# Low parts of the channel layers on GpSimd instead of VectorE, and a new order at the seam

## The edit

Four things change. (1) From unit 1 on, `weight_low`, `second_low` and `data_low` run on GpSimd instead of VectorE, with its semaphores `a_lo`, `w2_lo`, `xc_lo`; `a_low`, `w2_low` and `xc_low` go. (2) In the loop over units VectorE makes the weight sums before `hidden_low(n, 0)`, the data sums one unit earlier, and the `add_rest` steps stand at other places; ScalarE makes `second_high` right behind `hidden_high(n, 0)` and the data's high parts later in the unit but one unit earlier. (3) In the epilogue the `b` products run together, and P2 to P6 behind them; the steps of ScalarE and VectorE follow, with the transposes `ut0` to `ut3` ahead of most of unit 0's additions. (4) SyncE loads the weights of unit 2 and the second weights of unit 1 in the loop, behind the stores and row stores of the last batch, not ahead of them.

```diff
--- before.py
+++ after.py
@@ -67,7 +67,7 @@
         "V7 V8 b21 v2 + b31 v3 + v4 + u00 + u10 + u20 + u30 + u01 + u11 + u21 + u31 +").split()
     EPILOGUE_PE = (
         "g00 + g10 + g20 + g30 + g01 + g11 + g21 + g31 + y00 + y10 + y20 + y30 + y01 + t0 t1 y11 + y21 + y31 + a0 "
-        "t2 t3 a1 t4 a2 a3 a4 P0 P1 b00 P2 b10 P3 b20 P4 b30 b01 P5 b11 P6 b21 b31").split()
+        "t2 t3 a1 t4 a2 a3 a4 P0 P1 b00 b10 b20 b30 b01 b11 b21 b31 P2 P3 P4 P5 P6").split()
     PROLOGUE_ACT = (
         "qe0 qe1 e0 e1 qe2 e2 e3 o0 e4 o1 xh0 qe3 o2 e5 e6 wh0 o3 xh1 ze4 wh1 wh2 o4 e7 o5 e8 xh2 vr0 vr1 wh3 o6 "
         "o7 xh3 uu00 vh0 vr2 uu10 o8 uu20 xh4 vh1 vh2 uu30 wh4 vr3 vr4 wh5 vh3 uu01 vh4 uu11 uu21 uu31").split()
@@ -81,7 +81,7 @@
         "uu20 uu30 uu01 uu11 vh4 uu21 uu31").split()
     EPILOGUE_ACT = (
         "gh00 gh10 gh20 gh30 ae0 gh01 xe0 gh11 yy00 xe1 yy10 yy20 gh21 gh31 xe2 yy30 xe3 yy01 th0 th1 xe4 yy11 "
-        "yy21 xe5 yy31 we0 th2 th3 th4 ae1 xe6 ah0 ah1 pc0 he0 pc1 pc2 he1 he2 he3").split()
+        "yy21 xe5 yy31 we0 th2 th3 th4 ae1 xe6 ah0 ah1 pc0 pc1 pc2 he0 he1 he2 he3").split()
     PROLOGUE_DVE = (
         "ke0 m0 vo1 m1 r0 ke1 ke2 r1 m2 c0 hu0 m3 r2 c1 m4 vo2 r3 c2 m5 ke3 hv0 hv1 hv2 r4 c3 m6 xl0 lv0 hu1 hv3 "
         "c4 r5 r6 lv2 m7 wl0 c5 m8 xl1 vo3 r7 wl1 wl2 c6 xl2 hu2 r8 hu3 c7 vs0 vs1 wl3 vo4 vn0 xl3 c8 vl0 vn1 vs2 "
@@ -99,8 +99,8 @@
         "te30 te01 vn0 vs1 te11 vl0 te21 te31 vn1 ut0 vs2 ut1 vl1 vn2 vs3 vl2 vn3 ut2 ut3 vs4 kt0 vl3 vn4 kt1 vl4").split()
     EPILOGUE_DVE = (
         "sa00 sm00 gl00 sa10 sm10 gl10 sa20 sm20 sa30 gl20 as0 sm30 xs0 gl30 sa01 sa11 sm01 gl01 sm11 sa21 gl11 "
-        "sa31 xs1 sm21 sm31 xs2 gl21 gl31 as1 xs3 tl0 tl1 tl2 tl3 tl4 al0 al1 te00 cs0 te10 dh0 te20 te30 te01 "
-        "cs1 te11 dh1 dh2 cs2 te21 te31 dh3 ut0 ut1 ut2 ut3").split()
+        "sa31 xs1 sm21 sm31 xs2 gl21 gl31 as1 xs3 tl0 tl1 tl2 tl3 tl4 al0 al1 cs0 te00 te10 te20 te30 te01 te11 "
+        "te21 te31 ut0 ut1 ut2 cs1 ut3 cs2 dh0 dh1 dh2 dh3").split()
     PROLOGUE_POOL = (
         "n0 n1 lu0 n2 n3 lv1 n4 lv3 n5 n6 lu1 n7 lu2 n8 lu3 rs0 rs1 rs2 rs3 rs4").split()
     FIRST_POOL = (
@@ -117,7 +117,7 @@
         "pr22 pw23 pr23 lv22 pw24 pr24 lv23 pw25 pw26 pr25 pr26 lv24 pw27 pw28 pr27 pr28 lk30 st10 st11 st12 st13 "
         "lq30 sr10 lv30 sr11 sr12 sr13 lv31 pw30 pw31 pr30 pr31 pw32 pr32 pw33 pr33 lv32 pw34 pr34 lv33 pw35 pw36 "
         "pr35 pr36 lv34 pw37 pw38 pr37 pr38 st20 cx40 st21 sr20 st22 cx41 sr21 st23 sr22 sr23 cx42 ca40 ca41 cx43 "
-        "cw40 cw41 st30 st31 st32 st33 ca42 sr30 sr31 sr32 sr33").split()
+        "cw40 st30 sr30 sr31 sr32 sr33 st31 st32 st33").split()
     SEGMENTS = {"PE": [PROLOGUE_PE, FIRST_PE, LOOP_PE, LOOP_PE, EPILOGUE_PE], "ACT": [PROLOGUE_ACT, FIRST_ACT, LOOP_ACT, LOOP_ACT, EPILOGUE_ACT],
                 "DVE": [PROLOGUE_DVE, FIRST_DVE, LOOP_DVE, LOOP_DVE, EPILOGUE_DVE],
                 "POOL": [PROLOGUE_POOL, FIRST_POOL, LOOP_POOL, LOOP_POOL, EPILOGUE_POOL]}
@@ -347,9 +347,6 @@
         w2_in = [sem(f"w2_in{i}") for i in range(2)]
         w2_hi = sem("w2_hi")
         w2_lo = sem("w2_lo")
-        a_low = sem("a_low")
-        w2_low = sem("w2_low")
-        xc_low = sem("xc_low")
         xc_in = [sem(f"xc_in{i}") for i in range(2)]
         xc_sum = sem("xc_sum")
         xc_hi = sem("xc_hi")
@@ -610,8 +607,6 @@
                     load_data(0, x)
                 elif kind == "ca":
                     sp.wait_ge(*unit_full(("u", B - 1, 31)))
-                    if x == 2:
-                        sp.wait_ge(first_done, 7)
                     load_weights(x)
                 elif kind == "cw":
                     sp.wait_ge(*unit_full(("g", B - 1, 31)))
@@ -636,11 +631,12 @@
                 sp.dma_start(rows_out[at:at + P, :], osb[r % 4]).then_inc(o_stored[r % 4], 16)
 
             for n in range(1, NW + 1):
-                if 2 < n + 1 < NW:
+                if n + 1 < NW:
                     sp.wait_ge(first_done, 7 * n)
                     load_weights(n + 1)
-                if 2 <= n < NW:
-                    sp.wait_ge(second_done, 12 * (n - 1))
+                if n < NW:
+                    if n >= 2:
+                        sp.wait_ge(second_done, 12 * (n - 1))
                     load_second(n)
                 if n == 1:
                     sp.wait_ge(*unit_full(("acc_a", B - 1, KT - 1)))
@@ -749,6 +745,15 @@
                     second_low(x)
                 else:
                     piece_low(kind[1:], b, x)
+
+            for n in range(1, NW):
+                s, i = divmod(n, NI)
+                second_low(n)
+                if n + 1 < NW:
+                    weight_low(n + 1)
+                if s + 1 < NS:
+                    for k in ((), (), (), (0, 1), (2, 3, 4), (5, 6))[i]:
+                        data_low(s + 1, k)
 
         @block.scalar
         def _(act):
@@ -934,19 +939,17 @@
             for n in range(1, NW):
                 s, i = divmod(n, NI)
                 copy_part(n, 0)
-                if s + 1 < NS:
-                    for k in ((), (), (), (0, 1), (2, 3), (4, 5))[i]:
-                        data_high(s + 1, k)
-                if i == 0:
-                    data_high(s, 6)
                 hidden_high(n, 0)
+                second_high(n)
                 copy_part(n, 1)
                 if n + 1 < NW:
                     weight_high(n + 1)
                 copy_part(n, 2)
-                second_high(n)
                 hidden_high(n, 1)
                 hidden_high(n, 2)
+                if s + 1 < NS:
+                    for k in ((), (), (0, 1), (2, 3, 4), (5, 6), ())[i]:
+                        data_high(s + 1, k)
                 hidden_high(n, 3)
 
         @block.vector
@@ -1162,20 +1165,6 @@
                 dve.tensor_tensor(raw[:, 4], raw[:, 3], raw[:, 0], ALU.subtract).then_inc(a_sum, 1)
                 dve.wait_ge(a_sum, 4 * n + 3)
                 dve.tensor_tensor(raw[:, 6], raw[:, 1], raw[:, 4], ALU.subtract).then_inc(a_sum, 1)
-
-            def data_low(s, k):
-                c = SLOT_X[k]
-                dve.wait_ge(xc_hi, 7 * s + k + 1)
-                dve.tensor_tensor(x_at[s % 2][:, c, 1], x_raw[s % 2][:, c, 1], x_at[s % 2][:, c, 0].bitcast(F32), ALU.subtract) \
-                    .then_inc(xc_low, 1)
-
-            def weight_low(n):
-                dve.wait_ge(a_hi, n + 1)
-                dve.tensor_tensor(a_lo_at[n % 2], a_raw[n % 2], a_hi_at[n % 2].bitcast(F32), ALU.subtract).then_inc(a_low, 1)
-
-            def second_low(n):
-                dve.wait_ge(w2_hi, n + 1)
-                dve.tensor_tensor(w2_lo_at[n % 2], w2_raw[n % 2], w2_hi_at[n % 2].bitcast(F32), ALU.subtract).then_inc(w2_low, 1)
 
             def add_part(n, x):
                 dve.wait_ge(part_copied, 3 * n + (1, 3, 2)[x])
@@ -1251,41 +1240,35 @@
                 elif kind[0] == "l":
                     piece_low(kind[1:], b, x)
 
-            for n in range(1, NW):
+            for n in range(1, NW + 1):
                 s, i = divmod(n, NI)
                 r = 6 * (s - 1)
-                if s + 1 < NS:
-                    for k in ((), (), (), (), (0, 1), (2, 3, 4))[i]:
-                        data_low(s + 1, k)
-                if i == 0:
-                    data_low(s, 5)
-                    data_low(s, 6)
-                add_part(n, 0)
-                hidden_low(n, 0)
-                if n + 1 < NW:
-                    weight_sums(n + 1)
-                if s + 1 < NS and i in (2, 3):
-                    data_sum(s + 1, 2 * i - 4)
-                    data_sum(s + 1, 2 * i - 3)
-                if n + 1 < NW:
-                    weight_low(n + 1)
-                add_part(n, 1)
+                if n < NW:
+                    add_part(n, 0)
+                    if n + 1 < NW:
+                        weight_sums(n + 1)
+                    hidden_low(n, 0)
+                if s + 1 < NS and i in (1, 2):
+                    data_sum(s + 1, 2 * i - 2)
+                    data_sum(s + 1, 2 * i - 1)
                 if i == 0:
                     add_rest(r)
+                if n < NW:
+                    add_part(n, 1)
+                if i == 0:
                     add_rest(r + 1)
-                hidden_low(n, 1)
-                hidden_low(n, 2)
+                    add_rest(r + 2)
+                if n < NW:
+                    hidden_low(n, 1)
+                    hidden_low(n, 2)
                 if i == 0:
-                    add_rest(r + 2)
                     add_rest(r + 3)
-                second_low(n)
-                add_part(n, 2)
-                hidden_low(n, 3)
+                    add_rest(r + 4)
+                if n < NW:
+                    add_part(n, 2)
+                    hidden_low(n, 3)
                 if i == 0:
-                    add_rest(r + 4)
                     add_rest(r + 5)
-            for r in range(6 * (NS - 1), 6 * NS):
-                add_rest(r)
 
         @block.tensor
         def _(pe):
```

(16 more changed lines are left out.)

## The program it belongs to

```python
# B, H, S, D = 4, 8, 576, 64; all float32
scores = scale * np.matmul(q, k.transpose(0, 1, 3, 2))       # window of 64 tokens, causal
attn = softmax(np.where(mask, scores, -1e9))
x = np.matmul(attn, v) -> (4, 576, 512)
...
h = np.maximum(x @ w_in, 0.0)                                # 512 -> 1024
u, v = h[..., :512], h[..., 512:]
v_n = (v - mu) / np.sqrt(var + 1e-06)
v_s = np.einsum('ts,bsd->btd', w_spatial, v_n) + b_spatial[None, :, None]
x = (u * v_s) @ w_out                                        # 512 -> 512
...
xt = x.transpose(0, 2, 1)
h = np.maximum(xt @ w_tok1, 0.0) @ w_tok2                    # 576 -> 256 -> 576
u = x + h.transpose(0, 2, 1)
h2 = np.maximum(u @ w_ch1, 0.0) @ w_ch2                      # 512 -> 1536 -> 512
return (u + h2)                                              # (4, 576, 512)
```

## Where the time went without the edit

| | |
|---|---|
| median of 3 runs | 665.37 us (664.94 to 666.71) |
| the profiled execution's own time | 664.94 us |
| its span | 662.3 us |
| PE (TensorE) busy | 641.5 us, 97% |
| PE's weight loads busy | 591.0 us, 89% |
| DVE (VectorE) busy | 433.9 us, 66% |
| ACT (ScalarE) busy | 298.4 us, 45% |
| POOL (GpSimd) busy | 138.0 us, 21% |
| PE's share of the chain that ended last | 90% |
| mean granted TensorE clock | 0.991 of full |

### Profiler output for the unedited kernel

How to read it: one execution, slowest core, us unless ns; L and a number is a source line. 1 busy time by engine, 2 the same in 40 slices (tenths; PEclk the granted TensorE clock), 3 DMA queues, 4 the chain that set the end, 5 groups by cost and what they waited for, 6 DMA issues and landing times.

```text
span 662.3 us, 11538 instructions
## 1 busy us (share of the span) xinstructions
PE 641.5 (97%) x3917; PEld 591.0 (89%) x3917; DVE 433.9 (66%) x1073; ACT 298.4 (45%) x733; POOL 138.0 (21%) x232
## 2 busy tenths in 40 slices
PE   5999999999999999999999999999899999899995
PEld 4898999989999899998999998898788988789884
DVE  4987887577766777756473657667466667555533
ACT  4965457334573344633265335544245444244320
POOL 3551436511243212433019200000000000000000
PEclk9999999999999999999999999999899999899998
DMA  9868144586444863436620562325522322522313
GB/s 208 207 111 191 33 121 133 117 175 114 118 126 112 179 122 97 119 100 158 144 64 0 146 189 63 112 64 175 191 64 64 112 64 88 182 64 64 112 33 143
DMA packets 190872, 77.48 MB, mean 117 GB/s; under 512 B 127328, under 2 KB 177056, under 8 KB 190816
## 3 DMA queue, kind: packets, MB, share of 16 engines
q1 hardware_dynamic: 190816, 76.76, 44.8%
HBM read 55.49 MB, written 21.23 MB: 116 GB/s over the span
## 4 chain that ended last, share of the span: by engine, by line
PE 90%; DMA 3%; DVE 3%; ACT 1%; issue 1%; SPq 1%; POOL 1%; DVEq 0%; POOLq 0%; ACTq 0%
PE ps L1294 66%; PE ps L1395 13%; PE ps L1364 4%; PE ps L1334 4%; DMA early<-u_rows 2%; DMA early<-in_moe_w_spatial_dram 2%; PE ps L1458 1%; DVE front L1198 1%; DVE arena L1174 1%; ACT arena L874 1%; PE ps L1313 0%; DVE arena L1178 0%; PE ps L1383 0%; ACT arena L894 0%; PE ps L1344 0%
## 5 line engine op out<-in xcount | busy, mean ns | idle before, releaser
L1294 PE MATMUL ps<-arena 128*128 128x288 f32 (+3 forms) x2100 | 399.2, 343 | 5.3 <-DVE arena L1178 2.9
L1294 PEld LDWEIGHTS ps<-arena 128*128 128x128 f32 (+1 forms) x2100 | 336.7, 187 | 40.4 <-issue 3.5
L1294 PE MATMUL ps<-att_r,arena 128*128 128x384 f32 x504 | 102.5, 338 | 0.0
L1294 PEld LDWEIGHTS ps<-att_r,arena 128*128 128x128 f32 x504 | 90.9, 189 | 7.1
L1395 PE MATMUL ps<-arena 128*128 128x288 f32 (+1 forms) x560 | 89.6, 316 | 0.0
L1395 PEld LDWEIGHTS ps<-arena 128*128 128x128 f32 x560 | 80.5, 188 | 4.1
L691 POOL TENSOR_SCALAR att<-att,rinv 128x128 f32<-128x128 f32 x144 | 53.4, 392 | 97.3 <-DVE rinv L1009 97.1
L784 ACT ACTIVATE att<-att,nmax 128x128 f32<-128x128 f32 x144 | 56.0, 391 | 24.7 <-DVE nmax L998 24.2
L882 ACT ACTIVATE xT<-ps 128x384 f32<-128x384 f32 x54 | 26.6, 493 | 55.8 <-PE ps L1294 55.8
L1174 DVE TENSOR_TENSOR arena<-front,arena 128x1792 fp32r<-128x1792 f32 x16 | 32.4, 2024 | 21.3 <-ACT arena L874 21.2
L1184 DVE TENSOR_TENSOR vr<-ps,xT 128x384 f32<-128x384 f32 x36 | 20.0, 556 | 32.4 <-PE ps L1294 25.6
(11 more groups left out here) (101 smaller groups left out, 651.8 us busy)
## 6 DMA issues: line engine op xcount, KB each, us to landing
front<-in_moe_w_ch_dram SPq DMA_DIRECT2D x18, 512.0 KB, 4.8
prob_blocks<-att SPq DMA_DIRECT2D x27, 256.0 KB, 2.5
att<-prob_blocks SPq DMA_DIRECT2D x108, 64.0 KB, 2.0
u_scratch<-uy SPq DMA_DIRECT2D x16, 288.0 KB, 2.8
front<-in_moe_w_ch_dram SPq DMA_DIRECT2D x18, 256.0 KB, 2.9
front<-in_moe_w_ch_dram SPq DMA_DIRECT2D x36, 128.0 KB, 3.2
early<-u_rows SPq DMA_DIRECT2D x18, 256.0 KB, 4.1
att<-in_v_dram SPq DMA_DIRECT2D x16, 256.0 KB, 3.8
```

Source lines behind the costliest of these rows:

```text
L1294: ins = pe.matmul(dst, w[a], x[c], start=first and n == 0, stop=last and n == 2, skip_group_check=True)
```

## Forecast, written ahead of the run

TensorE was taken to bound the kernel in the channel stages. From 665.4 us, seam products +4.5, late loads +7.5, stage ends -6 and steady units +1.5 gave 672.9, say 673 us, range 666 to 682.

## On the chip

Run time went up by 1.6%.

The changed kernel takes 675.40 us (median of 4 runs, 674.79 to 676.52); beside it the kernel before took 665.15 us. The ratio is 1.0156, with a 95% interval of 1.0128 to 1.0185: about 10 us slower. The execution profiled after has a span of 674.7 us, 12.4 us more than before.

What follows compares the result with a forecast made beforehand.

Steps and rivals of the forecast that it cites:

- The first unit's products stand in a row: Seam: P5 waits about 0.9 us for a copy, unit 1 about 2.7 us for VectorE steps; with slower clock +4.5 us.
- The loads of the next weights stand behind the row stores: Seam: second weights issued at about 384 us, ScalarE stops ahead of a copy, stall 5 to 8 us; with clock +7.5 us.
- the steady units: Steady units: GpSimd's 4.07 us low parts end 3 us ahead of use, some late; 0 to 3 us over all units.
- -6 us at the two stage ends: Stage ends: second weights' low part on GpSimd no longer waits behind a residual; -3 us each, of about 4.5 lost.

## Review

### Why the prediction was right, and the one step that was not

The change moved the low parts of the channel layers from VectorE to GpSimd and put the seam to the last batch, the loads and the loop over weight units in a new order. 673 us was forecast, slower than the 665 of before, in a range of 666 to 682; it took 675.40 us, 1.0156 of before (1.0128 to 1.0185). Below, a unit is one of the 18 blocks of weights of the channel layers, 15.69 us each where TensorE never waits; units 0 and 1 follow the last batch (the seam), and units 7 and 13 are the stage ends, where the first products of one stage meet the last ones of the stage before.

**Main cause: the new seam.** With only the seam changed, low parts left on VectorE and the loop's order untouched, the kernel took 671.42 us against 664.96, that is 6.5 of the 10 us. It has two parts.

- *The first unit's products stand in a row.* Forecast at about 3.6 us of waiting, 4.5 with the clock. Unit 0 took 16.89 us instead of 13.77: +3.1 us, with waits of 0.67 us for a copy (0.9 was said) and 2.14 us for VectorE's steps (2.7 was said). Right; what the clock cost behind it lies in unit 1.
- *The loads of the next weights stand behind the row stores.* Forecast at +7.5 us: the second weights would be issued at 384 us, and ScalarE would stop for them ahead of a copy. They were issued at 381.9 us, ScalarE idled 5.38 us for them, and unit 1 took 23.66 us instead of 15.69: +8.0 us. ScalarE's wait was right; that the size came out was in part luck. The forecast took ScalarE's stall of 5 to 8 us for one of TensorE, but TensorE waited only 2.75 us for that copy. Another 1.55 us was a wait for a sum on VectorE that the forecast didn't have, and 3.7 us was slower work, at a mean clock of 0.86 (stretch of unit 1 in the changed kernel: us, busy time and instructions of PE, PEld, DVE, ACT, POOL, PEclk, DMA share, GB/s):

```profile
374.67:398.32 23.65, 19.35 (x78) 16.52 (x79) 9.84 (x13) 5.43 (x8) 6.38 (x2) 0.86 0.52 164
```

This load isn't alone either. With it issued early again the unit still took 23.42 us (the kernel 678.72), as ScalarE then stopped for unit 2's weights. With VectorE's data sums one unit later as well it took 18.59 us, and with the whole old seam and the late data sums 15.79. So three loads, each awaited ahead of a step that TensorE needs, share the cost; taking one away leaves the next. The rest of the change makes it worse: with the late loads but the old loop order and VectorE's low parts the unit took 20.23 us, 3.4 us less than in the changed kernel. There the data sums stand later, and no GpSimd step stretches them from 0.95 to 4.24 us.

**The move to GpSimd costs nothing in sum by itself.** Said as: a low part of 4.07 us ends 3 us ahead of its use, 0 to 3 us over all units. With the move alone the kernel took 664.57 us, 0.9997 of before (0.9975 to 1.0018); what it saved at the stage ends it lost in part in three units of 16.4 to 16.5 us. In the changed kernel eleven of the 16 units from 1 to 16 kept their 15.69 us to the hundredth beside GpSimd's steps of 4.15 us, and unit 14 took 15.74 (the others are unit 1, the two stage ends and unit 8). Unit 8 took 16.49 us, since one of VectorE's data sums, which the new loop order had put there, was held up beside a GpSimd step and the sum of two products that TensorE waited 0.51 us for stood behind it:

```profile
505.51 4.78 POOL L725 TENSOR_TENSOR arena<-front,arena 128x1792 fp32r<-128x1792 f32 x1
506.40 4.70 DVE L1157 TENSOR_TENSOR att<-att 128x768 f32<-128x768 f32 x1
...
511.02 0.55 DVE L1173 TENSOR_TENSOR vr<-ps,xT 128x384 f32<-128x384 f32 x1
```

With the data sums one unit later (and the second weights of unit 1 early) unit 8 took 15.69 us. So the forecast for the steady units was right, but GpSimd's steps do cost time where the new order puts a data sum beside them.

**The step that failed: -6 us at the two stage ends.** They gave -1.43 + 0.03, and 0.85 was lost in the units behind them, so -0.6 us. The wait that the forecast wanted gone is gone: the low part of the second weights no longer stands behind a residual, and with the move alone the waits of the two stage ends fell from 5.25 to 3.12 us (the stage ends from 20.25 and 20.34 us to 17.99 and 18.02, the clock staying full in that execution). But the new loop order put ScalarE's high part of the second weights ahead of a copy, and at a stage end these weights are loaded late, behind the output stores. In the changed kernel the waits there are 3.67 and 2.58 us, more than before; the 1.4 us gained came with the clock, whose mean was 1.00 there in the profiled execution and 0.92 in that of before. The two largest waits, from TensorE's timeline of the changed kernel:

```profile
489.34 6.85 PE L1277 MATMUL ps<-arena 128*128 128x384 f32 x33 [2.57 <-ACT xT L887]
...
588.19 1.28 PE L1277 MATMUL ps<-att_r,arena 128*128 128x384 f32 x6 [2.42 <-ACT xT L887]
```

With that step behind the third copy again (and GpSimd's low part of the weights ahead of that of the second weights) the stage ends took 18.53 and 17.53 us instead of 20.28 and 18.91, with waits of 2.04 and 1.24 us, at full clock in both; the kernel as a whole gained nothing by it (676.48 us), as unit 1 rose to 25.92. At the stage ends that is 3.1 of the 5.4 us by which the forecast was off here; 0.85 more is lost in the units behind, and for the remaining 1.4 no single cause was tried. The forecast had read the new order for the seam and not applied it to the stage ends, where the same loads are as late.

Term by term, forecast and measured from the starts of the units: seam 12.0 and 11.1, stage ends with the units behind them -6.0 and -0.6, the steady units 1.5 and none, and 0.2 measured ahead of the seam. That makes 7.5 and 10.7 us. The forecast was low because of the stage ends; the other two terms were too high by 2.4 us and made up for part of it.

What stays open: no run took back all three waits with the late loads kept, and no run has the new loop order with the low parts on VectorE, so that order's own share is not shown. How the clock falls behind a wait differs between executions, so a part of each unit's difference above is that of one execution.

### What to carry to other kernels

When loads are moved back in an issuing engine's queue, follow each to the first step that waits for it, and look at what stands behind that step in the same engine's program. A wait for a DMA placed one step ahead of a PSUM copy becomes a wait of TensorE, at every place in the kernel where that load is late, not only the one under study. Check all such waits together, since with several late loads taking one away can leave the time as it is. And read a stretch that got longer or shorter as two terms, TensorE's waits and its clock: a gain that is the clock's alone may not come again.

### What the hardware showed

VectorE's steps with two operands in SBUF were held up by GpSimd's tensor steps for up to the whole of one. Timeline of the kernel after, just ahead of unit 8 (start, us, engine, line, what):

```profile
491.92 4.09 POOL L725 TENSOR_TENSOR arena<-front,arena 128x1792 fp32r<-128x1792 f32 x1
492.45 3.97 DVE L1178 SCALAR_TENSOR_TENSOR arena<-vr,arena 128x384 fp32r<-128x384 f32 x1 [0.59 <-ACT arena L899]
...
496.35 0.55 DVE L1178 SCALAR_TENSOR_TENSOR arena<-ps,arena 128x384 fp32r<-128x384 f32 x1
```

The step from `vr` and `arena` took 3.97 us instead of 0.56 and ended within 0.5 us of GpSimd's; TensorE then waited 0.85 us for the step behind it, at the end of unit 7. Additions of a PSUM and an SBUF operand kept 556 ns on average over the whole kernel. The longest held step was a data sum of 4.70 us instead of 0.95. It works the other way too: a 2.39 us step of GpSimd took 3.10 us when it began at 488.89, during a data sum that had begun at 488.76. The Trainium skill, SBUF — State Buffer, section "Who interferes with whom", says that a "DVE instruction with two SBUF inputs contends with a GpSimd instruction that reads SBUF", and its section "Summary: rules for kernel authors" that of such a pair the second one to issue is blocked until the first finishes. The trace agrees: the VectorE step that began 0.53 us behind GpSimd's ended 0.41 us after it.

The clock did not follow the wait alone. After the same wait of 2.14 us at the seam it fell in one execution and not in another. Stretches of the kernel after, and then of the one with the second weights loaded early (us, busy time and instructions of PE, PEld, DVE, ACT, POOL, then PEclk, DMA share, GB/s):

```profile
374.60:379.00 4.40, 4.33 (x14) 3.78 (x15) 0.39 (x1) 0.49 (x1) 0.00 (x0) 0.61 0.87 224
```

```profile
374.70:379.00 4.30, 4.27 (x22) 3.90 (x23) 0.87 (x2) 0.49 (x1) 0.00 (x0) 1.00 0.88 226
...
394.80:399.00 4.20, 4.18 (x12) 3.91 (x13) 1.58 (x3) 1.33 (x3) 0.00 (x0) 0.50 0.14 41
```

At a mean of 0.61, which mixes the levels of 1.2 and 2.4 GHz, 14 matmuls were placed in 4.4 us, and 22 in 4.3 us at full clock; the 0.50 of the last line is 1.2 GHz throughout. The 8 matmuls fewer are about 1.6 us of work at full clock (8 x 4.3 / 22, an estimate), and by so much a forecast of one wait's cost was uncertain from the clock alone.
